# GpSimd scales three pieces of q, and the second prefix level works with PSUM operands

## The edit

GpSimd multiplies the first three pieces of q (`q_scaled`), and VectorE keeps the fourth (`q_scaled_last`), right after the first piece of k. Before each block step of the second level VectorE copies the last step of the block before it into PSUM (`block_end`). Both products read it there. The first product is written to SBUF, the second to PSUM, so that the subtraction and the addition also have one operand in each. Banks 6 and 7 become one tensor `pair`. Several loads share a semaphore now, to make room for the new ones, and TensorE clears bank 5 alone instead of banks 5 and 6.

```diff
-        bank = [ctx.enter_context(nc.psum_tensor(f"bank{i}", [P, 512], fp32)) for i in range(8)]
+        bank = [ctx.enter_context(nc.psum_tensor(f"bank{i}", [P, 512], fp32)) for i in range(6)]
+        pair = ctx.enter_context(nc.psum_tensor("pair", [P, 2, 512], fp32))
+        bank += [pair[:, i, :] for i in range(2)]
...
+            for p in range(NPC - 1):
+                rows = slice(p * PS, (p + 1) * PS)
+                pool.wait_ge(q_loaded[p], 16)
+                pool.wait_ge(s["prefix_done"], PIECE_DONE[p])
+                pool.tensor_tensor(QH[:, rows], A[:, rows], qq[:, rows].unsqueeze(2).broadcast_to([P, PS, 2, D]),
+                                   ALU.mult).then_inc(s["q_scaled"], 1)
...
-                   .then_inc(s["q_scaled"], 1)
+                   .then_inc(s["q_scaled_last"], 1)
...
+            t1 = wide[:, 2 * (C - PS) * D:2 * (C - PS + JB) * D].rearrange("p (n r d) -> p n r d", r=2, n=JB)
+            t2 = pair[:, :, 0:JB * D].rearrange("p r (n d) -> p n r d", n=JB)
+            y = pair[:, 0, JB * D:(JB + 2) * D].rearrange("p (n r d) -> p n r d", n=1, r=2)
+
+            def block_end(n):
+
+                dve.tensor_copy(y, A[:, n * JB + JB - 1:(n + 1) * JB]).then_inc(s["block_end"], 1)
+                dve.wait_ge(s["block_end"], n + 1)
+
+            def multiply_block(n):
+
+                x, step = A[:, n * JB:(n + 1) * JB], n - 1 + (JB - 1)
+                dve.tensor_tensor(t1, x, y[:, :, 0:1].broadcast_to([P, JB, 2, D]), ALU.mult)\
+                   .then_inc(s["prefix_prod"], 1)
+                dve.tensor_tensor(t2, x, y[:, :, 1:2].broadcast_to([P, JB, 2, D]), ALU.mult)\
+                   .then_inc(s["prefix_prod"], 1)
+                dve.wait_ge(s["prefix_prod"], step * 2 + 2)
+                dve.tensor_tensor(x[:, :, 0], t1[:, :, 0], t2[:, :, 1], ALU.subtract).then_inc(s["prefix_done"], 1)
+                dve.tensor_tensor(x[:, :, 1], t1[:, :, 1], t2[:, :, 0], ALU.add).then_inc(s["prefix_done"], 1)
+                dve.wait_ge(s["prefix_done"], step * 2 + 2)
+
             def finish_piece(p):
 
                 for n in range(max(p * NB // NPC, 1), (p + 1) * NB // NPC):
-                    multiply(A[:, n * JB:(n + 1) * JB], A[:, n * JB - 1:n * JB], JB, n - 1 + (JB - 1),
-                             2 * (C - PS) * D, 2 * (C - PS + JB) * D)
-                dve.wait_ge(s["prefix_done"], PIECE_DONE[p])
+                    block_end(n - 1)
+                    multiply_block(n)
 
             finish_piece(0)
             finish_piece(1)
             inv_sum(0)
-            scale_q(0)
             finish_piece(2)
             inv_sum(1)
-            scale_q(1)
             finish_piece(3)
             sharpen(0)
             scale_k(0)
-            scale_q(2)
+            scale_q(3)
             inv_sum(2)
-            scale_q(3)
...
-            for b in range(B):
-                pe.matmul(bank[5 + b][:, 0:H // 2 * C], ident[:], zeros[:, 0:H // 2 * C], start=True, stop=True)
+            pe.matmul(bank[5][:, 0:H // 2 * C], ident[:], zeros[:, 0:H // 2 * C], start=True, stop=True)
```

More of the change, by code:

```diff
@@ L264, in gated_scan_moe_glu_kernel @@
         ssq, ms, rms, rr, fac = (region(51456 + n * NT, NT) for n in range(5))
-        bank = [ctx.enter_context(nc.psum_tensor(f"bank{i}", [P, 512], fp32)) for i in range(8)]
-        names = """consts_ready y_cleared v_loaded wb_loaded v_turned v_evac v_scored v_ready wgate_loaded squares_ready norm2_ready mag_ready log_done mag_inverse vec_chain
+        bank = [ctx.enter_context(nc.psum_tensor(f"bank{i}", [P, 512], fp32)) for i in range(6)]
+        pair = ctx.enter_context(nc.psum_tensor("pair", [P, 2, 512], fp32))
+        bank += [pair[:, i, :] for i in range(2)]
+        names = """consts_ready y_cleared v_loaded v_turned v_evac v_scored v_ready small_loaded squares_ready norm2_ready mag_ready log_done mag_inverse vec_chain
             inv_summed inv_ready
-            a_scaled prefix_prod prefix_done q_scaled k_half k_scaled inv_squares q_turned q_evac k_turned k_evac k_evac_late
+            a_scaled prefix_prod prefix_done block_end q_scaled q_scaled_last k_half k_scaled inv_squares q_turned q_evac k_turned k_evac k_evac_late
             ends_ready ends_stored min_ready min_turned safe_ready
@@ L276, in gated_scan_moe_glu_kernel @@
             logit_ready expo_ready onehot_ready counts_done marks_ready is_pos_ready is_pos_used
-            src_copied src_ready entry_ready rank_ready order_stored order_loaded more_ready rg_loaded
+            src_copied src_ready entry_ready rank_ready order_stored order_loaded more_ready
             w1_high w1_ready w2_high w2_ready wgv_loaded wgv_high wgv_ready xdt_high xdt_ready
@@ L331, in _ @@
                 sp.dma_start(WB[side * DW:side * DW + D, :, side, :],
-                             moe_w_gate.rearrange("(h d) e -> d h e", d=D)).then_inc(s["wb_loaded"], 16)
+                             moe_w_gate.rearrange("(h d) e -> d h e", d=D)).then_inc(s["v_loaded"], 16)
             sp.dma_start(y_e[:, :, MB:CB, :].rearrange("e p j m -> p e (j m)"),
@@ L547, in _ @@
         def _(act):
-            act.dma_start(wgate[:], moe_w_gate.rearrange("(t p) e -> p t e", p=P)).then_inc(s["wgate_loaded"], 16)
+            act.dma_start(wgate[:], moe_w_gate.rearrange("(t p) e -> p t e", p=P)).then_inc(s["small_loaded"], 16)
             act.dma_start(rms_g[:], moe2_rms_g.rearrange("(t p) -> p t", p=P),
-                          allow_slow_non_contiguous=True).then_inc(s["rg_loaded"], 16)
+                          allow_slow_non_contiguous=True).then_inc(s["small_loaded"], 16)
             def raw(half, p):
@@ L804, in expert @@
                     if last and j == 1:
-                        act.wait_ge(s["rg_loaded"], 16)
+                        act.wait_ge(s["small_loaded"], 32)
                         xn_high(0)
@@ L948, in scale_k @@
                 link(dve.tensor_tensor(w, w, part(kk, p), ALU.mult))
-                dve.wait_ge(s["q_scaled"], p + 1)
+                if p < NPC - 1:
+                    dve.wait_ge(s["q_scaled"], p + 1)
+                else:
+                    dve.wait_ge(s["q_scaled_last"], 1)
                 n = PS // halves
@@ L1366, in v_scores @@
                 last.then_inc(s["v_scored"], 1)
-            pe.wait_ge(s["v_loaded"], 16)
-            pe.wait_ge(s["wb_loaded"], 32)
+            pe.wait_ge(s["v_loaded"], 48)
             flat_v = VV.rearrange("i n d -> i (n d)")
@@ L1387, in _ @@
                     pe.wait_ge(s["v_ready"], 2)
-                if g % (NG // NPC) == 0:
+                if g == NG - NG // NPC:
+                    pe.wait_ge(s["q_scaled_last"], 1)
+                elif g % (NG // NPC) == 0:
                     pe.wait_ge(s["q_scaled"], g // (NG // NPC) + 1)
@@ L1505, in _ @@
             with pe.If(ok < 1):
-                pe.wait_ge(s["wgate_loaded"], 16)
+                pe.wait_ge(s["small_loaded"], 32)
                 for t in range(NX):
```

## The computation

```python
# attention, for each batch and head, over t (S = 768, D = 48)
scale = np.minimum(mag, 0.999) / (mag + 1e-06)      # mag = |a|
a_re_n, a_im_n = a_re * scale, a_im * scale
new_re = ar * S_re - ai * S_im
new_im = ar * S_im + ai * S_re
S_re, S_im = new_re + outer(k[t], v[t]), new_im
y[t] = q[t] @ S_re
# then: x = y as 1536 rows of 384
# MoE: top-1 of 8 experts, capacity 384, relu(x @ w1) @ w2, times the gate
# GLU: xn = rmsnorm(x) * g;  out = (silu(xn @ w_gate) * (xn @ w_val)) @ w_out
```

## The kernel as it stood

| | us |
|---|---|
| median of 3 runs | 624.22 (623.13 to 625.68) |
| profiled execution | 625.55 |
| its span in the trace | 623.8 |
| TensorE busy | 510.7 (82%) |
| VectorE busy | 387.6 (62%) |
| ScalarE busy | 266.8 (43%) |
| GpSimd busy | 62.4 (10%) |
| share of the chain that ended last: PE / DVE / DMA | 69% / 7% / 3% |

### One profiled run, no edit

The page is one execution under the profiler, slowest core; times in us unless marked ns, Lnnn a source line. Parts: engine busy times, 40 slices in busy tenths (PEclk is TensorE's granted clock), DMA queues, the critical chain, the costliest instruction groups (busy, mean ns, idle before and its releaser), DMA issues.

```text
span 623.8 us, 9878 instructions
## 1 busy us (share of the span) xinstructions
PE 510.7 (82%) x3859; PEld 498.6 (80%) x3859; DVE 387.6 (62%) x672; ACT 266.8 (43%) x520; POOL 62.4 (10%) x77
## 2 busy tenths in 40 slices
PE   0039704177999952999999999999999999999998
PEld 0029604166999931999999999999999999999997
DVE  4999999997866653788878887445124313412321
ACT  4942226296233313765666676554025203502220
POOL 2000000001000004113731001401100010010000
PEclk9999997688999975899999999999999999999999
DMA  8990000114977146476898665501000000000001
GB/s 321 337 201 1 1 0 1 76 79 160 256 167 153 44 142 207 137 250 226 229 276 246 229 242 176 165 14 39 26 13 1 14 25 1 2 15 24 2 1 38
DMA packets 63278, 70.75 MB, mean 113 GB/s; under 512 B 34960, under 2 KB 52752, under 8 KB 62720
## 3 DMA queue, kind: packets, MB, share of 16 engines
q1 hardware_dynamic: 57248, 59.67, 33.0%
q0 software_dynamic: 2880, 7.30, 3.7%
q10 hardware_dynamic: 3104, 3.16, 1.4%
HBM read 55.89 MB, written 14.22 MB: 112 GB/s over the span
## 4 chain that ended last, share of the span: by engine, by line
PE 69%; DVE 7%; DMA 3%; issue 1%; ACT 0%; SPq 0%; DVEq 0%; POOL 0%; POOLq 0%
PE bank L1564 35%; PE bank L1650 12%; PE bank L1608 11%; PE bank L1423 3%; PE bank L1493 2%; DVE arena L953 2%; DMA arena<-x_scratch,src_i 2%; PE bank L1496 1%; PE bank L1449 1%; PE bank L1468 1%; PE bank L1573 1%; DVE arena L874 1%; DVE arena L948 1%; DMA arena<-decay_scratch 1%; DVE arena L873 1%
## 5 line engine op out<-in xcount | busy, mean ns | idle before, releaser
L1330 DVE TENSOR_TENSOR HF<-arena,bank 128x384 f32<-128x384 f32 x48 | 26.6, 553 | 91.1 <-PE bank L1564 86.7
L1564 PE MATMUL bank<-XNT,WG 128*128 128x384 f32 x432 | 82.9, 335 | 0.0
L1564 PE MATMUL bank<-XNT,WV 128*128 128x384 f32 x432 | 82.6, 334 | 0.0
L833 ACT ACTIVATE arena<-bank 128x384 f32<-128x384 f32 x48 | 23.6, 492 | 134.6 <-PE bank L1564 134.5
L1564 PEld LDWEIGHTS bank<-XNT,WV 128*128 128x128 f32 x432 | 75.6, 188 | 0.0
L1650 PE MATMUL bank<-WO,HT 128*128 128x384 f32 x432 | 75.5, 334 | 0.0
L1564 PEld LDWEIGHTS bank<-XNT,WG 128*128 128x128 f32 x432 | 75.4, 188 | 0.0
L1650 PEld LDWEIGHTS bank<-WO,HT 128*128 128x128 f32 x432 | 74.9, 188 | 0.0
L1564 PE MATMUL bank<-XDT,W 128*128 128x256 f32 x576 | 73.1, 289 | 1.6 <-DVE XDT L1204 1.3
L1564 PEld LDWEIGHTS bank<-XDT,W 128*128 128x128 f32 x576 | 72.5, 198 | 2.2 <-issue 2.2
L1354 PE MATMUL bank<-ident,arena 128*96 128x128 f32 x192 | 31.7, 342 | 46.1 <-DVE arena L937 39.0
(11 more groups left out here) (177 smaller groups left out, 791.0 us busy)
## 6 DMA issues: line engine op xcount, KB each, us to landing
S<-in_moe_w_dram SPq DMA_DIRECT2D x32, 768.0 KB, 7.0
kh_scratch<-arena SPq DMA_DIRECT2D x4, 1152.0 KB, 4.2
arena<-kh_scratch SPq DMA_DIRECT2D x6, 576.0 KB, 5.3
y_scratch<-arena ACTq DMA_DIRECT2D x16, 192.0 KB, 5.7
arena<-decay_scratch SPq DMA_DIRECT2D x14, 192.0 KB, 5.5
arena<-in_a_re_dram SPq DMA_DIRECT2D x4, 576.0 KB, 7.3
arena<-in_a_im_dram SPq DMA_DIRECT2D x4, 576.0 KB, 8.6
arena<-in_q_dram SPq DMA_DIRECT2D x4, 576.0 KB, 13.5
```

Source lines behind the costliest of these rows:

```text
L833: act.activation(SG[:, f % 2, :], bank[2 + f % 2][:, 0:TB], ACT.Silu)\
L1330: dve.tensor_tensor(HF[:, f % 2, :], SG[:, f % 2, :], bank[4 + f % 2][:, 0:TB], ALU.mult)\
L1564: last = pe.matmul(to, l, r, start=(n == 0), stop=(n == len(steps) - 1))
```

## Forecast, written ahead of the run

VectorE was taken to bound the kernel from the prefix products to the third piece of k; 7.4 us off and 2.4 us of copies make about 5.0 us less, 624.2 - 5.0 = 619.2, stated as 619.4 us, range 617.0 to 626.5.

## Timing with the edit

Change in run time: -0.66%.

The changed kernel takes 620.52 us (median of 15 runs, 617.88 to 622.62) against 624.12 us (15 runs, 622.92 to 625.88): a ratio of 0.9934, 95% interval 0.9917 to 0.9951, so 3.6 us less (3.1 to 5.2 by the interval). The profiled execution took 622.19 us, its span is 620.4 us.

A forecast was written before the change was run, and what follows sets the result against it.

The forecast's parts named there:

- The work taken off VectorE: Prefix products to third piece of k: three scalings of q, 2.47 us each, leave VectorE's chain, 7.4 us less.
- The copies: Before the block products: eleven added 128x96 copies on VectorE, about 0.22 us each with the step to the next instruction, 2.4 us.
- The block steps with an operand in PSUM at their old length: Second-level block products: 128x384 takes 553 ns with an operand in PSUM, 559 ns all in SBUF.
- The smaller loss: All 44 block steps: longer PSUM writes or reads, 0.05 us each, cost 2.2 us, giving 621.6 us.
- GpSimd's time: One scaling of q on GpSimd: 2.1 us as one stream, 6.4 us as three, under VectorE's 8 to 10 us.
- nothing behind VectorE has slack to swallow the gain: After the last scaling of k: store, scan, routing and experts are chained, so the 5.0 us pass through whole.
- The way to the other side: First two VectorE sums of squares: GpSimd's scaling locks each out about 5 us, giving 629 us; slower overall had chance 0.20.

## Afterwards

### Why the prediction was right, and which term was off

The prediction was 619.4 us, and the kernel took 620.52 us against 624.12 before. The main cause of the gain is as forecast: three scalings of q of 2.47 us each, 7.4 us, move to GpSimd from VectorE, the engine that bounds this stage, and the eleven copies into PSUM that the change adds cost only 3.1 us. In the trace VectorE's last scaling of k ends 4.25 us earlier (145.59 instead of 149.84 us). With the PSUM operands alone and q on VectorE the kernel took 626.88 us, 3.1 us over the 623.75 us of the kernel before beside it, so the gain comes from the work on GpSimd and the PSUM part is pure cost by itself. Two things came otherwise. A copy was priced too low, and the loss from GpSimd's scalings, named as a risk, stayed away by an order of starts that the prediction did not derive; in that it had luck.

The PSUM part is nevertheless what makes the gain possible. With q on GpSimd and the block steps all in SBUF the kernel took 630.13 us: a product of 0.95 us lasted 5.80 us, held up by GpSimd's scaling, three times.

Point by point:

- The work taken off VectorE, 7.4 us: right. The trace shows four scalings before and one after. The prediction called the three links of the chain of waits; that chain begins only at 114.22 us and holds the third one alone. The first two lie at 90.45 and 103.01 us, and there it is the busy share that carries the argument: between 89.1 and 114.2 us VectorE was busy for 24.59 of 25.1 us.
- The copies, forecast as 2.4 us in all at 0.22 us each: this term was too small. A copy was priced by the 202 ns of one from SBUF to SBUF, but into PSUM it takes 260 ns, and the block period went from 2.93 to 3.21 us (start to start of successive first products, 74.95 to 78.16 us after). That is 0.28 us eleven times, 3.1 us. Hence 7.4 - 3.1 = 4.3 us at VectorE, and not 5.0. The rows show this; the medians alone do not, as 3.1 to 5.2 us less would all agree with them.
- The block steps with an operand in PSUM at their old length: right, 954 to 956 ns against 957 and 951 for the products. The smaller loss of 0.05 us in each step did not come.
- GpSimd's time, estimated at 2.1 to 6.4 us from its memset: 5.06 us undisturbed. It is hidden behind the next piece of the prefix, which takes VectorE some 9.6 us.
- That nothing behind VectorE has slack to swallow the gain: nearly. In the two traces the first expert's matmuls start 3.55 us earlier (244.65 instead of 248.20), so 0.7 us of 4.25 are lost on the way. Up to the last score (224.09 and 219.98 us) it is 0.14 us. Then routing begins 1.39 us after that score instead of 0.99. The pause is 1.39 us in all three kernels with the block steps through PSUM and 0.99 us in both kernels without, so it seems to go with that part of the change; why, no run shows. A 0.78 us pause of TensorE's instruction issue stands in the chain of the changed kernel alone, and makes its routing another 0.3 us longer. The first gather of x rows, 9.18 us instead of 9.37, gives 0.2 us back.
- The way to the other side (a sum of squares locked out twice, 10 us lost, 629 us): it did not happen, but only because of the order of two starts, twice over. The sum starts 0.11 us before GpSimd's scaling, so GpSimd waits, 6.18 us instead of 5.06, and GpSimd has time. With the sum moved 0.3 us back the kernel took 628.86 us, the sum 6.09 us instead of 1.36. The prediction could not tell from the rows of before which would start first; it gave being slower a chance of 0.20, and that the good side came was luck.

The Trainium skill, "SBUF — State Buffer", section "Who interferes with whom", says that a VectorE instruction with two SBUF inputs contends with a GpSimd instruction that reads SBUF, that the ports they share are an exclusive lock, and that issue order decides who waits. The three kernels in which GpSimd scales q agree: 1.12 us more on GpSimd when VectorE was first, 4.7 to 4.9 us more on VectorE when GpSimd was.

A check on the sum, over four kernels: the end of VectorE's last scaling of k in the trace, against the kernel before, and the median against the one beside it. The three rows behind the last lines of the table, in its order:

```profile
150.09 2.63 DVE L958 TENSOR_TENSOR arena<-arena 128x1152 f32<-128x1152 f32 x2
...
152.06 2.63 DVE L964 TENSOR_TENSOR arena<-arena 128x1152 f32<-128x1152 f32 x2
...
153.99 2.63 DVE L964 TENSOR_TENSOR arena<-arena 128x1152 f32<-128x1152 f32 x2
```

| kernel | VectorE's end | time |
|---|---|---|
| the change | -4.25 us | -3.6 us |
| PSUM operands alone, q on VectorE | +2.9 us | +3.1 us |
| sums of squares behind GpSimd's start | +4.9 us | +5.1 us |
| GpSimd scales q, block steps in SBUF | +6.8 us | +6.4 us |

The time follows this one point of the kernel nearly one to one, within what the medians can tell (some 1 to 1.5 us either way).

### What to carry to other kernels

Work moved from VectorE to GpSimd cost VectorE nothing here as long as the VectorE instructions beside it read no more than one operand from SBUF. Look at every one in that window: the first with two that starts after GpSimd waits for the rest of the GpSimd instruction. Where such a neighbour can't be avoided, see that VectorE's starts first, by putting nothing ahead of it when both wait for the same event, and let GpSimd have the slack. Price a small copy into PSUM by a row that writes PSUM: at 96 elements per partition the destination made 58 ns of 260.

### What the runs showed of the hardware

- An instruction that waits for the other engine's access is recorded as long, not as idle: 5.80 us for a product of 0.95, 6.09 us for a sum of 1.36, 6.18 us for a GpSimd scaling of 5.06. The idle column shows nothing of it: with the sums of squares behind GpSimd's start it has 0.1 us before the four sums. The mean of a group does, 3716 ns for these four sums and 5808 ns for GpSimd's three scalings in the change.
- VectorE did not starve GpSimd by issuing back to back. With the block steps in SBUF the first product ran, then GpSimd got its turn ahead of the second, which was already due 0.9 us after the first had started.
- A margin of 0.11 us between two engines that are released by the same event decided 8.3 us of the kernel: with the sum moved 0.3 us back, GpSimd was first and the kernel took 628.86 us instead of 620.52. The margin came out the same way at both places of the profiled execution (90.72 and 90.83 us; 101.62 and 101.73 us), and again with the block steps in SBUF (93.76 and 93.87 us; 108.67 and 108.78 us). That it also held in the other executions is not traced, but none of the 15 took more than 622.62 us, and the traced one took 622.19.
- The first gather of x rows before the experts, an indirect DMA in the chain of all five kernels, took 9.37 us before and 9.18 after, 6.14 us with the block steps in SBUF, 7.42 us with q back on VectorE, and 7.49 us with the sums of squares behind GpSimd's start. The spans of single profiled executions therefore differ by less than the medians: with the block steps in SBUF 627.2 us of span against 623.8, 3.4 us, where the medians say 6.4. What sets its length is left open.
